# First convolution of a fused three-layer kernel: VectorE in two interleaved token halves, another loading queue for the filter, three products of zeros

### What does this kernel compute?

```python
w = weight - np.max(weight, axis=-1, keepdims=True)
w = np.exp(w)
w = w / (np.sum(w, axis=-1, keepdims=True) + 1e-09)
out = np.einsum('hk,bskhg->bshg', w, x_unf)      # x_unf: the 7 tokens up to s, K = 7
x = out.reshape(B * S, D)
x = (1 / (1 + np.exp(-(x @ w_gate)))) * (x @ w_val) @ w_out
h = x @ w_in
out = np.where(h > 0, h, np.exp(np.minimum(h, 0)) - 1) @ w_out2
```

### What was edited?

- VectorE works on tokens 120 to 511 of the first block (before: 136 to 511), in two halves of 196 whose taps alternate, each with its own wait; GpSimd has 120 tokens.
- `conv_w` is fetched by a DMA issued on ScalarE's queue, ahead of its first table load; before, it was the first issue on SyncE's, ahead of `x_in` and `x_ahead`.
- The sum and the reciprocal of the filter are made for each part by itself, the first part's first.
- TensorE multiplies zeros in three products of 340 columns instead of four of 290.
- `opening` takes tiles 0 and 1 first, then tile 2, and moves the third part of the features behind the first low products; ScalarE splits the weights of tile 2 after its exchange.
- Counts of semaphores are adapted in the rest of the kernel, whose work is unchanged.

```diff
-POOLED = 136
-IDLE = 290
+POOLED = 120
+MIDDLE = (POOLED + T) // 2
+IDLE = 340
@@ sync
-            sp.dma_start(cw[:], conv_w).then_inc(cw_loaded, 16)
             sp.dma_start(x_in[:, 0], x_windows[0][:, 0]).then_inc(x_loaded, 16)
             sp.dma_start(below[:, 0:T + PAIRED - 1], x_ahead).then_inc(ahead_loaded, 16)
@@ tensor, opening
-                pe.wait_ge(x_hi, 1)
+                pe.wait_ge(first_tapped, 2 * K)
                 pe.wait_ge(pooled_done, 1)
-                for t in range(3):
+                for t in range(2):
                     pe.wait_ge(g_hi, t + 1)
                     both(t, 0, 0)
                 pe.wait_ge(x_exchanged, 2)
-                for t in range(3):
+                for t in range(2):
                     both(t, 1, 0)
-                pe.wait_ge(x_hi, 2)
-                for t in range(3):
-                    both(t, 2, 0)
+                pe.wait_ge(g_hi, 3)
+                both(2, 0, 0)
+                both(2, 1, 0)
                 pe.wait_ge(x_ready, 1)
                 for t in range(3):
                     both(t, 0, 1)
+                pe.wait_ge(x_hi, 1)
+                for t in range(3):
+                    both(t, 2, 0)
@@ tensor
-            for _ in range(4):
+            for _ in range(3):
                 nc.tensor.matmul(hid[0][:, 0:IDLE], nc.const_aps.tensor(0.0, [P, P], F32),
                                  nc.const_aps.tensor(0.0, [P, IDLE], F32), start=True, stop=True)
             convolve(z_acc[0])
@@ scalar
+            act.dma_start(cw[:], conv_w).then_inc(cw_loaded, 16)
             act.wait_ge(warm_set, 1)
             set_table(ACT.Exp, 0)
...
-            for t in range(3):
+            for t in range(2):
                 split_g_weights(t)
             act.wait_ge(pooled_done, 1)
             exchange_x(0, 0, ys, 1)
-            act.wait_ge(cw_step, 2)
+            split_g_weights(2)
+            act.wait_ge(cw_step, 4)
             act.wait_ge(conv_done, 1)
@@ vector
-            def first_tap(k):
-                token, part = x_in[:, 0, POOLED + k:T + k], z_acc[1][:, POOLED:T]
+            def first_tap(k, half):
+                at, end = ((POOLED, MIDDLE), (MIDDLE, T))[half]
+                token, part = x_in[:, 0, at + k:end + k], z_acc[1][:, at:end]
                 if k == 0:
-                    nc.vector.tensor_scalar(part, token, taps[:, 0, 0:1], None, ALU.mult).then_inc(tap_done, 1)
+                    nc.vector.tensor_scalar(part, token, taps[:, 0, 0:1], None, ALU.mult).then_inc(first_tapped, 1)
                 else:
-                    dve.wait_ge(tap_done, k)
...
+                    dve.wait_ge(first_tapped, 2 * k - 1 + half)
+                    total = ys[:, 0, at:end] if k == K - 1 else part
+                    nc.vector.scalar_tensor_tensor(total, token, taps[:, 0, k:k + 1], part,
+                                                   ALU.mult, ALU.add).then_inc(first_tapped, 1)
@@ vector
-            dve.wait_ge(cw_exped, 2)
-            nc.vector.tensor_reduce(cw_sum[:], raised[:, 0:2], AX_X, ALU.add).then_inc(cw_step, 1)
-            dve.wait_ge(cw_step, 1)
-            nc.vector.reciprocal(cw_inv[:], cw_sum[:]).then_inc(cw_step, 1)
+            dve.wait_ge(cw_exped, 1)
+            nc.vector.tensor_reduce(cw_sum[:, 0:1], raised[:, 0:1], AX_X, ALU.add).then_inc(cw_step, 1)
+            dve.wait_ge(cw_step, 1)
+            nc.vector.reciprocal(cw_inv[:, 0:1], cw_sum[:, 0:1]).then_inc(cw_step, 1)
+            dve.wait_ge(cw_exped, 2)
+            nc.vector.tensor_reduce(cw_sum[:, 1:2], raised[:, 1:2], AX_X, ALU.add).then_inc(cw_step, 1)
             dve.wait_ge(cw_step, 2)
             nc.vector.tensor_scalar(taps[:, 0], raised[:, 0, 0:K], cw_inv[:, 0:1], None,
                                     ALU.mult).then_inc(taps_ready, 1)
+            dve.wait_ge(cw_step, 3)
+            nc.vector.reciprocal(cw_inv[:, 1:2], cw_sum[:, 1:2]).then_inc(cw_step, 1)
             dve.wait_ge(taps_ready, 1)
             dve.wait_ge(x_loaded, 16)
             for k in range(K):
-                first_tap(k)
+                for half in range(2):
+                    first_tap(k, half)
             exchange_first()
```

More of the change, by code:

```diff
@@ L129, in ffn_kernel @@
         tap_done = sem("tap_done")
+        first_tapped = sem("first_tapped")
+        mixed_set = sem("mixed_set")
         tapped_set = sem("tapped_set")
@@ L264, in _ @@
                 load_g(t)
-            sp.wait_ge(tap_done, 3 * K)
+            sp.wait_ge(tap_done, 2 * K)
             load_x(2)
@@ L270, in _ @@
             with sp.Fori(0, LOOPS) as i:
-                sp.wait_ge(tap_done, (2 * K) * (i + 3) - K)
+                sp.wait_ge(tap_done, (2 * K) * (i + 2))
                 load_x(i + 3)
@@ L561, in split_x @@
             def split_x(j, c):
-                act.wait_ge(tap_done, (2 * K) * j + K * c)
+                act.wait_ge(tap_done, (2 * K) * (j - 1) + K * (c + 1))
                 mix = y_acc[c][:] if isinstance(j, int) and j == 1 else mixed[:, c]
@@ L566, in exchange_x @@
             def exchange_x(j, part, inp, half=None):
-                if part == 0:
-                    act.wait_ge(x_hi, 2 * j + 1)
+                if part == 0 and j:
+                    act.wait_ge(x_hi, 2 * j)
+                elif part == 0:
+                    act.wait_ge(first_tapped, 2 * K)
                 else:
@@ L724, in tap @@
                 else:
-                    dve.wait_ge(tap_done, (2 * K) * j - K + m)
+                    dve.wait_ge(tap_done, (2 * K) * (j - 1) + m)
                     mix = nc.vector.scalar_tensor_tensor(total, token, taps[:, c, k:k + 1], before, ALU.mult, ALU.add)
                 mix.then_inc(tap_done, 1)
-            def first_tap(k):
-                token, part = x_in[:, 0, POOLED + k:T + k], z_acc[1][:, POOLED:T]
+            def first_tap(k, half):
+                at, end = ((POOLED, MIDDLE), (MIDDLE, T))[half]
+                token, part = x_in[:, 0, at + k:end + k], z_acc[1][:, at:end]
                 if k == 0:
-                    nc.vector.tensor_scalar(part, token, taps[:, 0, 0:1], None, ALU.mult).then_inc(tap_done, 1)
+                    nc.vector.tensor_scalar(part, token, taps[:, 0, 0:1], None, ALU.mult).then_inc(first_tapped, 1)
                 else:
-                    dve.wait_ge(tap_done, k)
[L738 to L743, removed]
+                    dve.wait_ge(first_tapped, 2 * k - 1 + half)
+                    total = ys[:, 0, at:end] if k == K - 1 else part
+                    nc.vector.scalar_tensor_tensor(total, token, taps[:, 0, k:k + 1], part,
+                                                   ALU.mult, ALU.add).then_inc(first_tapped, 1)
             def exchange_first():
-                dve.wait_ge(x_hi, 1)
+                dve.wait_ge(first_tapped, 2 * K)
                 dve.wait_ge(pooled_done, 1)
@@ L754, in first_mixed @@
                 nc.vector.scalar_tensor_tensor(mixed[:, 0, POOLED:T], token, taps[:, 0, K - 1:K], part,
-                                               ALU.mult, ALU.add).then_inc(tap_done, 1)
+                                               ALU.mult, ALU.add).then_inc(mixed_set, 1)
             def split_first(c):
                 if c == 0:
-                    dve.wait_ge(tap_done, K)
+                    dve.wait_ge(mixed_set, 1)
                     dve.wait_ge(pooled_done, 2)
@@ L764, in split_first @@
                 else:
-                    dve.wait_ge(x_hi, 2)
+                    dve.wait_ge(x_hi, 1)
                     nc.vector.scalar_tensor_tensor(ys[:, 3], z_acc[0][:], cw_inv[:, 1:2],
@@ L770, in split_x @@
             def split_x(j, c, inp):
-                dve.wait_ge(x_hi, 2 * j + c + 1)
+                dve.wait_ge(x_hi, 2 * j + c)
                 nc.vector.tensor_tensor(inp[:, 2 * c + 1], y_acc[c][:], inp[:, 2 * c].bitcast(F32),
@@ L912, in split_x @@
             def split_x(j):
-                pool.wait_ge(x_hi, 2 * j + 1)
+                pool.wait_ge(x_hi, 2 * j)
                 nc.gpsimd.tensor_tensor(xs[:, 1], mixed[:, 0], xs[:, 0].bitcast(F32),
@@ L917, in split_x @@
                 pool.wait_ge(x_ready, 2 * j + 1)
-                pool.wait_ge(x_hi, 2 * (j + 1))
+                pool.wait_ge(x_hi, 2 * j + 1)
                 nc.gpsimd.tensor_tensor(xs[:, 3], mixed[:, 1], xs[:, 2].bitcast(F32),
@@ L982, in _ @@
             split_g_weights(BY_POOL[2])
-            pool.wait_ge(cw_step, 2)
+            pool.wait_ge(cw_step, 4)
             nc.gpsimd.tensor_scalar(taps[:, 1], raised[:, 1, 0:K], cw_inv[:, 1:2], None,
```

### What does the profiler show before the change?

One profiled execution on the slowest core, in us unless ns is written; L12 is line 12 of the kernel. 1 busy time (PEld: TensorE's weight loads), 2 busy tenths in 40 slices (PEclk: granted clock), 3 DMA queues, 4 the chain that ended last, 5 costly groups with the idle time before them and its releaser, 6 DMA issues.

```text
span 1173.6 us, 27176 instructions
## 1 busy us (share of the span) xinstructions
PE 1169.1 (100%) x10236; PEld 1161.6 (99%) x10236; DVE 915.1 (78%) x1495; ACT 633.0 (54%) x1095; POOL 86.6 (7%) x94
## 2 busy tenths in 40 slices
PE   9999999999999999999999999999999999999998
PEld 7999999999999999999999999999999999999998
DVE  8688777787777877778777778777778777787786
ACT  7555455454554645546455554655546555455554
POOL 6241000010100101001010010100101001010000
PEclk9999999999999999999999999999999999999999
DMA  6111101001010011100111010110100101101000
GB/s 211 47 53 31 32 18 49 18 18 31 22 45 18 18 31 36 31 18 18 31 36 31 18 30 20 35 31 18 36 31 18 31 18 36 31 18 31 14 7 27
DMA packets 14022, 38.04 MB, mean 32 GB/s; under 512 B 2224, under 2 KB 2224, under 8 KB 14000
## 3 DMA queue, kind: packets, MB, share of 16 engines
q1 hardware_dynamic: 13920, 37.61, 11.2%
q10 hardware_dynamic: 80, 0.13, 0.0%
HBM read 15.71 MB, written 6.29 MB: 19 GB/s over the span
## 4 chain that ended last, share of the span: by engine, by line
PE 100%; DVE 0%; ACT 0%; issue 0%; DVEq 0%
PE hid L292 55%; PE z_acc_a L310 15%; PE y_acc_a L310 11%; PE z_acc_b L310 10%; PE y_acc_b L310 8%; PE hid L504 0%; PE z_acc_a L364 0%; PE y_acc_a L292 0%; DVE z_out L813 0%; ACT z_low L593 0%; PE y_acc_b L292 0%; DVEq L812 0%
## 5 line engine op out<-in xcount | busy, mean ns | idle before, releaser
L292 PE MATMUL hid<-xs,gw 64*128 64x512 f32 x3222 | 599.6, 386 | 0.0
L292 PEld LDWEIGHTS hid<-xs,gw 64*128 64x128 f32 x3222 | 506.9, 184 | 0.0
L292 PE MATMUL hid<-ys,ew 64*128 64x512 f32 x2160 | 469.4, 386 | 0.0
L554 ACT ACTIVATE curve<-hid 128x512 f32<-128x512 f32 x446 | 266.8, 598 | 273.0 <-PE hid L292 271.0
L559 ACT CAST h_split<-hidden 128x512 fp32r<-128x512 f32 x437 | 269.6, 617 | 248.2 <-DVE hidden L826 218.0
L292 PEld LDWEIGHTS hid<-ys,ew 64*128 64x128 f32 x2160 | 373.9, 184 | 0.0
L310 PE MATMUL z_acc_a<-h_split,ew 64*128 64x512 f32 x1440 | 364.6, 386 | 0.0
L786 DVE TENSOR_TENSOR h_split<-hidden,h_split 128x512 fp32r<-128x512 f32 x437 | 305.5, 699 | 32.5 <-ACT h_split L559 27.2
L310 PE MATMUL y_acc_a<-h_split,gw 64*128 64x512 f32 x1080 | 302.2, 386 | 0.0
L310 PEld LDWEIGHTS z_acc_a<-h_split,ew 64*128 64x128 f32 x1440 | 265.0, 184 | 0.0
L310 PE MATMUL z_acc_b<-h_split,ew 64*128 64x512 f32 x960 | 255.8, 386 | 0.0
(11 more groups left out here) (113 smaller groups left out, 508.2 us busy)
## 6 DMA issues: line engine op xcount, KB each, us to landing
x_in<-x_windows SPq DMA_DIRECT2D x15, 518.0 KB, 3.3
ys<-ys SPq DMA_DIRECT2D x30, 256.0 KB, 3.6
xs<-xs SPq DMA_DIRECT2D x30, 256.0 KB, 3.4
out<-z_out SPq DMA_DIRECT2D x16, 256.0 KB, 2.1
raw_g<-g_weights SPq DMA_DIRECT2D x12, 288.0 KB, 4.6
raw_e<-e_weights SPq DMA_DIRECT2D x8, 384.0 KB, 5.7
out<-z_out SPq DMA_DIRECT2D x15, 128.0 KB, 2.3
hidden<-x_windows SPq DMA_DIRECT2D x1, 518.0 KB, 6.7
```

The source lines that it names most:

```text
L292: return nc.tensor.matmul(acc[:], w[rows, at:at + P], inp[rows, features], start=s == 0, stop=s == last)
L554: nc.scalar.activation(curve[:, t % 2], source[:], func).then_inc(curve_done, 1)
```

### What were the times without the change?

| what | value |
|---|---|
| time, median of 3 runs | 1175.8 us (1175.44 to 1176.19) |
| span of the profiled execution | 1173.6 us |
| PE busy | 1169.1 us (100%) |
| DVE busy | 915.1 us (78%) |
| ACT busy | 633.0 us (54%) |
| POOL busy | 86.6 us (7%) |
| chain that ended last | PE 100% |

### What was predicted before the run?

TensorE was taken to bound the kernel, busy for 1169.1 of 1173.6 us. Its opening was expected 0.3 to 0.5 us earlier, from fewer zeros less a slow first pass: 1175.8 - 0.4 = 1175.4 us, between 1174.8 and 1176.1.

### Faster or slower?

The edit hardly moved the run time (+0.13%).

The changed kernel takes 1177.05 us in the median of 21 runs (1176.78 to 1178.18), the kernel before 1175.68 us (1175.44 to 1176.39): 1.37 us slower, a ratio of 1.0013 with a 95% interval of 1.0007 to 1.0019. Forecast were 1175.4 us and a range of 1174.8 to 1176.1.

A forecast was written before the change was run, and what follows sets the result against it.

The forecast's parts named there:

- TensorE bounds the kernel: Whole kernel: TensorE is busy for 1169.1 of 1173.6 us, so the opening can only move when its real work starts.
- the data lands up to 0.40 us earlier: Opening fetches: with the filter's issue off SyncE's queue, the data behind it can land up to 0.40 us earlier.
- Fourteen taps of 196 tokens take 3.8 us: VectorE's first block: 0.27 us estimated per tap of 196 columns beside another, so 14 take 3.8 us against 4.5.
- GpSimd's share: First block on GpSimd, ending at 8.52 us before: 12% fewer tokens, some 0.4 us less.
- No new wait that lasts: TensorE's opening: the changed order brings no lasting new wait, with TensorE's opening 0.3 to 0.5 us earlier.
- Fewer zeros save 0.5 us: TensorE before the convolution: 1020 columns of zeros for 1160 save about 0.5 us of 4.20.
- one slow pass of the convolution: TensorE's convolution: its first pass may run at the zeros' slow rate and give back some 0.2 us.
- the way to end slower: Fewer zeros and a gap keep TensorE slow through convolution and part of the opening: about 1179.7 us; chance of slower 0.03.

### Why was the prediction wrong?

The forecast was 0.4 us faster; measured was 1.37 us slower. The main cause is the filter's fetch: moved to ScalarE's queue, it is issued at the same moment as the large fetch of the features and lands 1.1 us later. With the fetch alone moved to ScalarE's queue the kernel before went from 1175.64 to 1176.57 us, and with it alone put back the changed kernel fell from 1177.05 to 1176.08: 0.93 and 0.97 us of the 1.37. In neither comparison do the ranges of the runs touch.

- **TensorE bounds the kernel, so only the start of its opening counts.** Right. The 2.5 us between the two profiled spans are the 2.5 us by which the opening began later (11.22 against 8.71 us). They are more than the 1.37 of the medians, because a long execution of the changed kernel was profiled and a short one of before.

- **Without the filter ahead of it on SyncE's queue, the data lands up to 0.40 us earlier.** This step failed, and it cost the most. The features are issued at 0.80 instead of 1.25 us and do land earlier (2.7 us behind their issue), but nothing gains by that, since the taps need features and filter. The filter is issued at 0.80 in both kernels and landed 1.1 us later in the changed one, at 3.69. The forecast followed the data that moved up in the queue and took the small transfer that now shares the DMA engines with it for unchanged. At most 0.23 us of this are the queue's own: fetched through ScalarE's queue with the features left at 1.25 us and only another filter-sized fetch beside it, the filter was in use at 2.83 us. The nearness of the features decides:

| features issued behind the filter by | filter and features on the queues of | filter in use at |
|---|---|---|
| 0 us (changed kernel and three more) | ScalarE, SyncE | 3.72 to 3.79 us |
| 0.16 us | SyncE, ScalarE | 3.18 us |
| 0.33 us | SyncE, ScalarE | 2.57 us |
| 0.45 us (kernel before and six more) | SyncE, SyncE | 2.44 to 2.64 us |
| 0.45 us, a second filter-sized fetch beside it | ScalarE, SyncE | 2.83 us |

  The view of DMA queues shows both at work in the changed kernel, between 2.5 and 3.0 us: SyncE's queue (q1) has 89 packets of 0.17 MB and 89.5% of the sixteen engines' time, ScalarE's (q10) 94 packets of 0.01 MB and 13.6%. How the engines choose between them, no view shows:

```profile
q1 hardware_dynamic: 89, 0.17, 89.5%
q10 hardware_dynamic: 94, 0.01, 13.6%
```

  The Trainium skill, page "DMA: Bandwidth & Descriptors", section "Issuing engines are not separate DMA queues", says that transfers of all issuing engines run on the same 16 DMA engines and interleave, and that a second issuer saves only the time to issue. This case's traces agree: 0.45 us of issue were saved and 1.1 us of landing lost.

- **Fourteen taps of 196 tokens take 3.8 us, where seven of 376 took 4.5, by an estimate of 0.27 us apiece.** Wrong in size, and so the gain is gone. No row gives the 0.27: the 0.64 us of a dependent tap shared out by columns make 0.33, and 0.33 was measured. A half lasts 0.42 us and the next begins 0.33 us after it, so only 0.09 us overlap; the pair takes 0.66, one dependent tap of 376 tokens 0.65. With the halves alone put into the kernel before, the taps ended 0.19 us later than before, at 8.85, and the time was 1175.98 beside 1175.83 us: no gain. GpSimd's share did shrink as forecast, from 4.30 to 3.91 us, but VectorE's taps end behind it.

- **No new wait that lasts comes from the changed order.** Wrong. With the new order alone the kernel before took 1175.99 us in place of 1175.66; with the old order put back in the changed kernel, with the filter's fetch already back on SyncE's queue, the time fell from 1176.08 to 1175.66 (two of 11 runs were near 1177.5). In the trace with the new order and the fetch back, TensorE's weight loads wait 0.4 us for ScalarE's exchange (before: 0.2), because two tiles cover less time than three, and then 0.4 us for the weights of tile 2, whose split now stands behind the exchange. In the profile with the new order alone the convolution ended late and neither wait shows. The forecast did not line up ScalarE's work against the products.

- **Fewer zeros save 0.5 us, less some 0.2 for one slow pass of the convolution; the way to end slower was fewer zeros with a gap behind them that leave TensorE slow, at 1179.7 us.** The zeros did end 0.45 us earlier (4.58 against 5.03), but that bought nothing, since the convolution's inputs were not there. In the changed kernel TensorE waited for the diagonal matrices, which ScalarE makes from the filter. With the three products of 340 columns alone put into the kernel before, it waited 0.22 us for `x_ahead` and began the convolution 0.03 us earlier, and the time was the same (1175.62 beside 1175.64 us). The mechanism of the slower end is real, and its price was too high. What counts is the gap, and here the fewer zeros and the late filter made it together: with the three products alone it was 0.22 us and one of 11 runs was long, with the late filter alone 0.27 us and none of 11. In the profiled execution of the changed kernel TensorE was idle for 0.67 us and then made passes of 0.85 us for 512 columns, against 0.43 before: half the rate. The convolution took 6.04 us for 3.92. In the timing it makes only some runs long: with a fourth product of zeros in the changed kernel the median fell by no more than 0.12 us, while the highest run fell from 1178.18 to 1177.06.

Added one by one to the kernel before, the parts come to 0.93 (fetch) + 0.33 (order) + 0.15 (halves) - 0.02 (zeros) = 1.39 us; the whole is 1.37. The last two are within the scatter of the runs. The sum of the filter in two parts was never tried alone.

### What carries over to other kernels?

A small transfer that a chain waits for should have the DMA engines to itself: issue it first, and the large one far enough behind it, also when they are on different queues; here 0.33 us was enough and 0.16 us was not. When one transfer is moved, ask of every other in flight at that moment when it will land now. And where an engine is bound by an in-order stream, check for each group of products in a new order whether the helper engine's result is there when the work ahead of it is done: a shorter group in front leaves the helper less time.

### What did the runs show of the hardware?

- **Idle time on a TensorE that has only begun to work makes long executions a matter of chance.** With one product of zeros fewer the kernel before had four runs at 1175.5 and seven at 1177.1 to 1177.8 us. With the old order in the changed kernel seven runs lay at 1176.3 to 1176.5 and four at 1177.5 to 1178.0. Gaps of 0.67 and 0.76 us had passes of 0.85 us in one profile and of 0.43 in the other. Four kernels had a gap of only 0.2 us in their profile, behind three products of 340 columns and with the filter on SyncE's queue; of their 44 runs three took 1177.39, 1177.66 and 1177.88 us, the others 1176.23 or less; of the 120 runs of the kernel before, with no gap, none passed 1176.43. A smaller scatter is there without a gap: the convolution took 3.92 us in the profile of before, and 4.47, 4.55 and 4.61 us, with a pass of 0.79 to 0.85, in three others that had none.

- **The granted clock did not show it.** It reads 1.00, the level of 2.4 GHz, in every one of the first 12 microseconds of every profile here, also where a pass takes 0.85 us. The weight loads of the convolution in the changed kernel, one a pass, show the rate by their spacing and length:

```profile
7.93 0.34 PEld L366 LDWEIGHTS z_acc_a<-below,z_out 128*128 128x128 f32 x1 [0.52 <-issue]
8.79 0.34 PEld L366 LDWEIGHTS z_acc_a<-below,z_out 128*128 128x128 f32 x1 [0.52 <-issue]
9.64 0.34 PEld L366 LDWEIGHTS z_acc_a<-below,z_out 128*128 128x128 f32 x1 [0.52 <-issue]
10.27 0.19 PEld L366 LDWEIGHTS z_acc_a<-below,z_out 128*128 128x128 f32 x1 [0.29 <-issue]
```

  From 0.34 us a load and 0.85 from one to the next it goes to 0.19 us at 10.27. That the clock is what halved is an inference from the factor of two; no row shows it. The Trainium skill, page "TensorE: Matmul & The Clock Gate", section "What's actually happening", has two levels, 1.2 and 2.4 GHz, with the lower one as the default; passes of 0.85 and 0.43 us stand in that ratio. Its section "Seeing it yourself" warns that recorded clock events have been unreliable, and a column of 1.00 beside passes at half the rate fits that.

- **Splitting a dependent VectorE chain of this length hides nothing.** Operations of 196 elements last 0.42 us, those of 376 elements 0.61. So 180 elements cost 0.19 us, and some 0.2 us of each operation do not depend on its size (worked out from these two). Two independent halves begin 0.33 us apart and overlap by 0.09 us, less than the second half's fixed part.
